# Attention steps with VectorE's work in another order, global keys at a step's front, and large loads issued earlier

### Which function is being tuned?

```python
scores = scale * np.matmul(q, k.transpose(0, 1, 3, 2))
rel = pos[:, None] - pos[None, :]
is_global = pos[None, :] < int(n_global)            # n_global = 8
is_local = (rel >= 0) & (rel < int(n_local))        # n_local = 96
keep = is_global | is_local
scores = scores + bias[None, :, :, :]               # -slope of the head * distance
scores = np.where(keep, scores, -1000000000.0)
a = np.exp(scores - np.max(scores, axis=-1, keepdims=True))
a = a / (np.sum(a, axis=-1, keepdims=True) + 1e-09)
attn_out = np.matmul(a, v)
...
h = x @ w_in                                         # 1536 x 512 @ 512 x 1024
solu = h * softmax(h)
x = layer_norm(solu) * g_ln @ w_out
g = leaky(x @ moe2_w_in, alpha)                      # 512 x 2048
out = g @ moe2_w_out
```

### What was edited?

VectorE's order within a step becomes: maxima, the next bias table (steps 0 to 2), the copy of an output, the copy of transposes, and the reciprocals last. Before, the reciprocals stood ahead of the copy of transposes. The sums get a fifth column, set to 1.0 once, so that the addition and the reciprocal run on five columns. TensorE does the transposes ahead of the values, and the values three steps behind the scores, not four. `glob_keys` moves from the end of a pair's last step to its front. The weights' pieces are split at other steps, and the second piece of the MLP's input one step earlier. The transposes of one half write 84 rows instead of 116. At the start the loads of the first pair wait for the limits; the second pair, the first values and the first weights are issued right behind them, without waiting for the first scores, and the weights are issued two pairs earlier. Two register loads of VectorE move behind the first maxima.

```diff
--- before.py
+++ after.py
@@ -41,13 +41,16 @@
 
 
 
-    LAG_T, LAG_V = 2, 4
+    LAG_T, LAG_V = 2, 3
     ROWS = (BEFORE[0] + GLOB + P) // 2
+    FIRST_ROWS = WIN // 2
     SHIFT = (BEFORE[0] - BEFORE[1]) // 2
 
     ZEROS = 2 * SHIFT
     PLACE = ZEROS + WIN
     DEEP = 4
+
+    SUMS = 5
     RING = 4
     PR = 6
 
@@ -99,9 +102,9 @@
         g_nmx = small("g_nmx", [P, 1])
         g_sum = small("g_sum", [P, 1])
         nmx = small("nmx", [P, RING, 2])
-        rsum = small("rsum", [P, 2, 4])
-        den = small("den", [P, 4])
-        inv = small("inv", [P, 2, 4])
+        rsum = small("rsum", [P, 2, SUMS])
+        den = small("den", [P, SUMS])
+        inv = small("inv", [P, 2, SUMS])
         gcol = small("gcol", [P, K1])
         acol = small("acol", [P, K2])
         b_nmx = small("b_nmx", [P, 2])
@@ -152,12 +155,12 @@
         qT = at("qT", M2 + 12288, [P, DEEP, S])
         sb = at("sb", M2 + 57344, [P, RING, 2, WIN])
         vw = at("vw", M2 + 32768, [P, DEEP, TILES, 2, P])
-        pr = at("pr", M2, [P, 2 * PR * PLACE + ZEROS])
+        pr = at("pr", M2, [P, 2 * PR * PLACE])
 
         pT = at("pT", XH + 16384, [P, 2, 2, 2, 2, P])
         TW = 2 * WIN
-        rel_i = at("rel_i", XH + 16384, [P, 2, TW], i32)
-        far = at("far", XH + 16384 + 2688, [P, TW])
+        rel_i = at("rel_i", XH + 12288, [P, 2, TW], i32)
+        far = at("far", XH + 12288 + 2688, [P, TW])
         bias = at("bias", WK, [P, H, TW])
         kT = at("kT", WK + 10752, [P, DEEP, REG * (TILES + 1)])
         tab = at("tab", M2 + 24576, [P, 3, TW])
@@ -215,7 +218,7 @@
         g_pt_done, g_pt_evac, g_pv_done, g_x_ready = (sem("g_pt_done"), sem("g_pt_evac"), sem("g_pv_done"),
                                                       sem("g_x_ready"))
         iota_done, ident_ready, zeros_ready = sem("iota_done"), sem("ident_ready"), sem("zeros_ready")
-        tab_step, bias_made = sem("tab_step"), sem("bias_made")
+        tab_step, bias_made, sums_set = sem("tab_step"), sem("bias_made"), sem("sums_set")
         glob_ready = sem("glob_ready")
         s_done, max_done, exp_done = sem("s_done"), sem("max_done"), sem("exp_done")
         den_ready, inv_ready, pn_ready = sem("den_ready"), sem("inv_ready"), sem("pn_ready")
@@ -279,21 +282,22 @@
                   .then_inc(arrived[n], 16)
 
             sp.dma_start(lim_i[:, 2:4], n_global.to_broadcast([P, 2])).then_inc(lim_in, 16)
+
+            sp.wait_ge(lim_in, 32)
             for m in range(PER_PAIR):
                 toks = slice(2 * P * m, 2 * P * (m + 1))
                 sp.dma_start(qT[:, 0, toks], q[0, :, toks]).then_inc(first_in[m], 16)
-
-            sp.wait_ge(s_done, 1)
             load_qk(1)
             load_v(0)
-            sp.dma_start(gcol[:, :], g_ln).then_inc(vec_in, 16)
-            sp.dma_start(acol[:, :], alpha).then_inc(vec_in, 16)
+            load_weights(wi_raw, w_in, wi_in, 0)
             for u in range(1, PAIRS):
                 if u + 1 < PAIRS:
                     load_qk(u + 1)
                 load_v(u)
-                if 2 <= u < 2 + PARTS:
-                    load_weights(wi_raw, w_in, wi_in, u - 2)
+                if u < PARTS:
+                    load_weights(wi_raw, w_in, wi_in, u)
+            sp.dma_start(gcol[:, :], g_ln).then_inc(vec_in, 16)
+            sp.dma_start(acol[:, :], alpha).then_inc(vec_in, 16)
             for n in range(PARTS):
                 load_weights(wo_raw, w_out, wo_in, n)
 
@@ -354,8 +358,9 @@
             nc.gpsimd.memset(kT[:, :, 0:REG], 0.0)
             nc.gpsimd.memset(vw[0:BEFORE[0] // 2, :, 0, :, :], 0.0)
 
-            for n in range(2 * PR + 1):
-                last = nc.gpsimd.memset(pr[:, PLACE * n:PLACE * n + ZEROS], 0.0)
+            nc.gpsimd.memset(pr[:, :].rearrange("p (n c) -> p n c", c=PLACE)[:, :, 0:ZEROS], 0.0)
+
+            last = nc.gpsimd.memset(pT[:, :, :, :, :, 0:HALF], 0.0)
             last.then_inc(zeros_ready, 1)
 
             nc.gpsimd.iota(g_key_i[:, :], pattern=[[1, S]], base=0, channel_multiplier=0).then_inc(g_iota_done, 1)
@@ -412,8 +417,8 @@
                 last.then_inc(pn_ready, 1)
 
 
-            IN_AT = {7: 0, 9: 1, 10: 2, 12: 3, 13: 4, 15: 5, 16: 6, 18: 7}
-            X_AT = {19: 0, 21: 1}
+            IN_AT = {5: 0, 7: 1, 9: 2, 11: 3, 13: 4, 14: 5, 16: 6, 17: 7}
+            X_AT = {19: 0, 20: 1}
             for m in range(STEPS):
                 normalise(m)
                 if m in IN_AT:
@@ -492,9 +497,9 @@
                             for c in range(2):
 
                                 rows = slice(HALF * c, HALF * (c + 1))
-                                first = at0 + h + (ZEROS if c == 0 else 0)
-                                last = nc.tensor.transpose(ptps[c][0:ROWS, e, j, h, :],
-                                                           pr[rows, first:first + 2 * ROWS - 1:2], ident[rows, rows])
+                                first, n = ((at0 + h + ZEROS, FIRST_ROWS), (at0 + h, ROWS))[c]
+                                last = nc.tensor.transpose(ptps[c][0:n, e, j, h, :],
+                                                           pr[rows, first:first + 2 * n - 1:2], ident[rows, rows])
                 last.then_inc(t_done, 1)
 
             def values(m):
@@ -597,10 +602,10 @@
 
             for m in range(STEPS):
                 scores(m)
+                if m >= LAG_T:
+                    transposes(m - LAG_T)
                 if m >= LAG_V:
                     values(m - LAG_V)
-                if m >= LAG_T:
-                    transposes(m - LAG_T)
                 if m == STEPS - 2:
 
                     pe.wait_ge(max_done, 4 * m)
@@ -608,7 +613,6 @@
                     up(0, 0, parts=range(0, 2))
                 if m == STEPS - 1:
                     up(0, 0, parts=range(2, 4))
-            values(STEPS - 4)
             transposes(STEPS - 2)
             pe.wait_ge(max_done, 4 * STEPS)
             up(0, 1, parts=range(0, 2))
@@ -702,7 +706,8 @@
             def evac_p0(m):
                 wait(act, pv_done, m - 1)
                 act.wait_ge(t_done, m + 1)
-                nc.scalar.activation(pT[0:ROWS, m % 2, :, :, :, 0:HALF], ptps[0][0:ROWS, :, :, :, :], ACT.Copy)\
+                nc.scalar.activation(pT[0:FIRST_ROWS, m % 2, :, :, :, 0:HALF], ptps[0][0:FIRST_ROWS, :, :, :, :],
+                                     ACT.Copy)\
                     .then_inc(p0_evac, 1)
 
             def evac_x(m):
@@ -728,11 +733,6 @@
                                      ACT.Copy).then_inc(glob_ready, 1)
 
             act.dma_start(lim_i[:, 0:2], n_local.to_broadcast([P, 2])).then_inc(lim_in, 16)
-            for m in range(PER_PAIR):
-                act.dma_start(regions(0)[:, 2 * m:2 * m + 2, GLOB:REG],
-                              k[0, :, 2 * P * m:2 * P * (m + 1)].rearrange("p (t n) -> p t n", n=P))\
-                   .then_inc(first_in[m], 16)
-
             def general_pair(u):
                 act.dma_start(g_q[:, :], q[bass.ds(u, 1), :, :].rearrange("u p n -> p (u n)")).then_inc(g_in, 16)
                 act.dma_start(g_kT[:, :], k[bass.ds(u, 1), :, :].rearrange("u p n -> p (u n)")).then_inc(g_in, 16)
@@ -762,6 +762,11 @@
 
             act.wait_ge(ident_ready, 1)
             nc.scalar.activation(warm[:, :], ident[:, 0:1], ACT.Exp)
+            act.wait_ge(lim_in, 32)
+            for m in range(PER_PAIR):
+                act.dma_start(regions(0)[:, 2 * m:2 * m + 2, GLOB:REG],
+                              k[0, :, 2 * P * m:2 * P * (m + 1)].rearrange("p (t n) -> p t n", n=P))\
+                   .then_inc(first_in[m], 16)
             glob_keys(0)
             act.wait_ge(route_ready, 1)
             with act.If(act.value_load(route[0:1, 0:1], min_val=0, max_val=1) == 1):
@@ -799,10 +804,10 @@
                                          x2ps[m].rearrange("p (k n) -> p k n", k=2), ACT.Copy).then_inc(x2_evac, 1)
 
             for m in range(STEPS):
+                if m % PER_PAIR == PER_PAIR - 1 and m + 1 < STEPS:
+                    glob_keys((m + 1) // PER_PAIR)
                 exps(2 * m)
                 exps(2 * m + 1)
-                if m % PER_PAIR == PER_PAIR - 1 and m + 1 < STEPS:
-                    glob_keys((m + 1) // PER_PAIR)
                 if m >= LAG_T:
                     evac_p0(m - LAG_T)
             evac_x(STEPS - 4)
@@ -1016,16 +1021,16 @@
                 nc.vector.tensor_copy(x_or_spare[:, bass.ds(at_col, 2 * P)], banks[2][:, m % 2, 0:2 * P])\
                     .then_inc(x_ready, 1)
 
+            nc.vector.memset(rsum[:, :, SUMS - 1:SUMS], 1.0).then_inc(sums_set, 1)
             limits()
             tables()
             bias_of(0)
+            dve.wait_ge(sums_set, 1)
             dve.wait_ge(route_ready, 1)
             with dve.If(dve.value_load(route[0:1, 0:1], min_val=0, max_val=1) == 1):
                 general_keys()
                 with dve.Fori(0, B) as b:
                     general_batch(b)
-            keep_x = dve.value_load(route[0:1, 1:2], min_val=0, max_val=1)
```

(14 more changed lines are left out.)

### Where does the old version spend its time?

One profiled execution on the slowest core, in us unless ns is written; L12 is line 12 of the kernel. 1 busy time (PEld: TensorE's weight loads), 2 busy tenths in 40 slices (PEclk: granted clock), 3 DMA queues, 4 the chain that ended last, 5 costly groups with the idle time before them and its releaser, 6 DMA issues.

```text
span 517.8 us, 8513 instructions
## 1 busy us (share of the span) xinstructions
PE 489.3 (95%) x3288; PEld 415.3 (80%) x3288; DVE 260.5 (50%) x690; ACT 142.1 (27%) x362; POOL 184.4 (36%) x271
## 2 busy tenths in 40 slices
PE   5588888899999999999999999999999999999997
PEld 4367666678989898998988888888888888888885
DVE  3567777466867566666254443433433434334331
ACT  1656665434242332424111010021100102101002
POOL 4456777399999402112399900000000000000000
PEclk8578989899999999999999999999999999999999
DMA  2999951006000000036200000002000002000002
GB/s 71 243 245 231 208 177 62 1 1 244 1 2 1 0 2 1 0 91 240 78 0 0 2 0 1 0 1 81 1 0 1 1 0 82 0 1 1 1 0 81
DMA packets 17353, 27.90 MB, mean 54 GB/s; under 512 B 1632, under 2 KB 8352, under 8 KB 17312
## 3 DMA queue, kind: packets, MB, share of 16 engines
q1 hardware_dynamic: 16352, 26.95, 18.8%
q10 hardware_dynamic: 960, 0.39, 0.3%
HBM read 24.20 MB, written 3.15 MB: 53 GB/s over the span
## 4 chain that ended last, share of the span: by engine, by line
PE 82%; DVE 6%; issue 5%; ACT 5%; DMA 1%; POOL 1%; DVEq 0%; ACTq 0%
PE bank L668 25%; PE bank L650 25%; PE bank L554 12%; PE bank L581 11%; ACT pr L697 4%; PE bank L513 3%; PE bank L496 2%; PE bank L479 2%; PE bank L566 2%; DVE den L997 1%; DMA lim_i<-in_n_global 1%; POOL pr L410 1%; DVE stats L1052 1%; DVE solu L1045 1%; ACT eb L777 0%
## 5 line engine op out<-in xcount | busy, mean ns | idle before, releaser
L1132 DVE TENSOR_SCALAR gw<-bank,acol 128x512 f32<-128x512 f32 x48 | 36.0, 750 | 158.8 <-PE bank L650 158.8
L848 ACT ACTIVATE gh<-gw 128x512 fp32r<-128x512 f32 x48 | 30.4, 633 | 216.3 <-DVE gw L1134 216.3
L650 PE MATMUL bank<-xh,w1h 128*128 128x512 f32 x192 | 74.9, 390 | 0.0
L650 PE MATMUL bank<-xl,w1h 128*128 128x512 f32 x192 | 74.7, 389 | 0.0
L650 PE MATMUL bank<-xh,w1l 128*128 128x512 f32 x192 | 74.7, 389 | 0.0
L668 PE MATMUL bank<-w2h,gh 128*128 128x512 f32 x192 | 74.7, 389 | 0.0
L668 PE MATMUL bank<-w2l,gh 128*128 128x512 f32 x192 | 74.7, 389 | 0.0
L668 PE MATMUL bank<-w2h,gl 128*128 128x512 f32 x192 | 74.7, 389 | 0.0
L581 PE MATMUL bank<-lnh,woh 128*128 128x256 f32 x192 | 54.4, 283 | 0.2 <-issue 0.2
L581 PE MATMUL bank<-lnh,wol 128*128 128x256 f32 x192 | 54.3, 283 | 0.0
L581 PE MATMUL bank<-lnl,woh 128*128 128x256 f32 x192 | 54.3, 283 | 0.0
(11 more groups left out here) (101 smaller groups left out, 817.0 us busy)
## 6 DMA issues: line engine op xcount, KB each, us to landing
w_raw<-in_moe_w_in SPq DMA_DIRECT2D x4, 1024.0 KB, 6.7
w_raw<-in_moe_w_out SPq DMA_DIRECT2D x4, 1024.0 KB, 9.6
vw<-in_v SPq DMA_DIRECT2D x8, 384.0 KB
out<-ostg SPq DMA_DIRECT2D x12, 256.0 KB, 2.2
qT<-in_q SPq DMA_DIRECT2D x7, 384.0 KB, 9.4
kT<-in_k SPq DMA_DIRECT2D x7, 384.0 KB, 14.7
wi_raw<-in_moe_w_in SPq DMA_DIRECT2D x4, 512.0 KB, 14.9
wo_raw<-in_moe_w_out SPq DMA_DIRECT2D x4, 512.0 KB, 7.2
```

The costliest lines, as they stand in the source:

```text
L650: last = nc.tensor.matmul(gps[n % 4], w[:, q, kk, P * c:P * (c + 1)], x, start=(kk == 0 and w is w1h and x is hi), stop=(kk == KD - 1 and ...
L848: nc.scalar.activation(gh[n % GRING][:, :], gw[:, n % 2, :], ACT.Copy).then_inc(gh_ready, 1)
L1132: nc.vector.tensor_scalar(dst, src, 0.0, acol[:, f:f + 1], ALU.min, ALU.mult).then_inc(gneg_done, 1)
```

### What were the times without the change?

| what | value |
| --- | --- |
| median of 3 runs | 516.75 us (516.73 to 520.03) |
| the profiled execution's own time | 519.56 us |
| its span in the trace | 517.8 us |
| TensorE (PE) busy in the span | 489.3 us, 95% |
| VectorE (DVE), ScalarE (ACT), GpSimd (POOL) busy in the span | 260.5, 142.1, 184.4 us |
| 20 to 50 us: PE, DVE, ACT, POOL busy | 24.55, 19.79, 18.41, 15.67 us; granted clock 0.73 and 0.74 |
| 50 to 90 us: PE, DVE, ACT, POOL busy | 33.36, 30.21, 25.73, 31.33 us; granted clock 0.91 and 1.00 |
| 110 to 210 us: PE busy | 99.81 of 100 us |
| one step at full clock on PE (at 80 us) | scores 0.80, values 1.09, transposes 1.09 us; scores start to scores start 2.96 us |
| one step on ACT (at 79 us) | exponentials from 79.09 to 80.87 us, then a copy of 0.57 us |

### What was predicted before the run?

Before the first MLP, a loop of maxima, exponentials, sums, reciprocals and copy bounds each step; afterwards TensorE is busy. Gains 9 + 3 + 2.5 + 1 = 15.5 us from 516.75 give 501; predicted 501.5 us, range 495.5 to 509.

### Faster or slower?

Change in run time: -2.7%.

The changed kernel took 504.44 us (median of 4 runs, 502.62 to 505.74) beside 517.85 us for the kernel before in the same comparison: a ratio of 0.9734, with a 95% interval of 0.968 to 0.9787. The profiled execution took 505.74 us, with a span of 503.9 us where it was 517.8. Forecast were 501.5 us, in a range of 495.5 to 509.

The account below looks back on a forecast made before the run.

Parts of the forecast that it names:

- VectorE's copy of the transposes out of the loop: In each step: the 0.68 us copy leaves the loop bounding a step, as VectorE does it while ScalarE computes.
- TensorE is full from the first MLP's start on: From 95.69 us TensorE is busy without a gap that matters, so the gain is what brings that start forward.
- one product by the values less: Behind the first MLP's start: one product by the values less was to give 1 us.
- The steps: Steps before the first MLP: 3.1 to 3.2 us each instead of 3.62, 0.45 us less, 9 us over 20 steps.
- The floor: Lower limit of a step: TensorE's own step, 2.96 us in the table.
- steps with a split: Steps where GpSimd splits (1.54 and 1.9 us of split): a little more than TensorE's own step of 2.96 us.
- Five columns: VectorE's addition for the sums, 0.83 us beside a GpSimd split, would escape that wait; no row shows it.
- The start: Up to the first maximum: limits alone land 2 to 3 us earlier, register loads save about 1; counted 2.5 us.
- Keys and the earlier input piece: Global keys at a step's front and the second input piece one step earlier: about 3 us more.
- The rival: First pair's keys held up behind large loads, ScalarE stalls, clock stays 0.74: near 521 us; no separate chance given.

### Why was the prediction right, and which steps of it missed?

The forecast was 501.5 us by a gain of 15.5 us (516.75 less 15.5 is 501.25). Measured were 504.44 us, and a gain of 13.4 us in time and 13.9 us in span. The main cause is the one named: VectorE's copy of the transposes out of the loop of maxima, exponentials and reciprocals. With the copy alone put back behind the reciprocals, the changed kernel took 511.95 us, 7.5 us more (6.2 us between the profiled spans), and VectorE's wait for the exponentials was back at 16.0 us where it is 4.1. That is a little over half of the gain. Another 4.4 us stand on the new start, the earlier loads and the earlier splits together: with all three as before the kernel took 508.83 us.

The span's 13.9 us, read from the two traces: 1.0 us at the first normalising (16.05 to 15.04 us), 8.0 us in the 21 steps behind it (76.04 to 68.02 us), 2.3 us from the twenty-second normalising to the first MLP (3.60 to 1.33 us), and 2.6 us behind that (422.1 to 419.5 us).

- **TensorE is full from the first MLP's start on, so only that start counts.** Right: it moved from 95.69 to 84.39 us, 11.3 us of 13.9. Behind it one product by the values less gave 1.0 us, as forecast. Another 1.4 us was not forecast: the first twelve matmuls took 4.33 us before and 2.97 us after. In the trace before, the granted clock was 0.50, its lower level, from 97.0 to 100.0 us, and a pair of these matmuls took 1.05 us where it takes 0.62 at the upper level. TensorE had been idle 1.87 us just ahead of them, but that is not shown to be the cause: with the copy alone moved ahead in the kernel before it was idle for 2.00 us there, and the twelve took 2.98 us. So this part may belong to the profiled execution of the kernel before (519.56 us, where the median was 516.75) and not to the change.
- **The steps, forecast at 0.45 us less and 9 us in all.** The size was nearly right (0.38 us and 8.0 us; the stretch has 21 steps, the forecast counted 20), but partly by luck, as it does not fall where the prediction put it. The floor was put at TensorE's own step of 2.96 us, and that was read from a step in which TensorE stood idle for 0.2 us. Where it has no gap, scores follow scores after 2.77 us, before as after; the rows are two of the kernel before and two of the changed one:

```profile
88.03 0.80 PE L479 MATMUL bank<-kT,qT 64*64 64x168 f32 x16 [1.13 <-issue]
90.79 0.80 PE L479 MATMUL bank<-kT,qT 64*64 64x168 f32 x16
...
54.38 0.80 PE L484 MATMUL bank<-kT,qT 64*64 64x168 f32 x16
57.15 0.80 PE L484 MATMUL bank<-kT,qT 64*64 64x168 f32 x16
```

From the first split on, a step without a split took 3.1 to 3.4 us before and takes 2.6 to 2.8 us now, less behind two splits in a row. On the other side, steps with a split were forecast a little above the floor. They had mostly taken 3.80 us; of the ten in this stretch five still do (normalise, split, and an addition on VectorE that waits for the split), four take 3.43 us, which is GpSimd's own work without a gap, and one takes 5.51 us with a pause of TensorE in it. The mean is 3.24 us.
- **Five columns would free the addition from GpSimd's split.** Wrong; the prediction had said that no row shows it. The addition on five columns still takes 1.03 us beside a split's subtraction and 0.17 us without one, and ends as the subtraction ends (34.12 and 34.09 us). The Trainium skill, "VectorE: DVE Perf Modes", section "What auto-detection actually checks", lets a one-source operation within SBUF use two ports where the outermost sizes above one of source and destination are both even or equal; five and five are equal. By the Trainium skill, "SBUF — State Buffer", section "Who interferes with whom", such an operation and one of GpSimd exclude each other for a whole instruction. By that rule an addition on five columns waits for GpSimd as one on four does, and the trace agrees: 1.03 us against 0.17.
- **The start, forecast at 2.5 us.** It gave 1.5 us at the first maximum and 1.0 us at the first normalising. The limits came 1.3 us earlier, not 2 to 3. VectorE's first conversion, of four elements, then took 2.40 us instead of 1.35 and ended at 7.02 us, as GpSimd's last memset did (6.99 us); before it had ended at 7.30 us, with GpSimd's iota (7.27 us). Most of what was left came from the register loads, 1.3 us ahead of the first maxima in the trace before (11.94 to 13.22 us) and now behind them.
- **Keys and the earlier input piece, forecast at 3 us together.** The keys gave nothing that can be told: putting them alone back left the time at 504.0 us. The input piece brought the MLP from 3.60 to 1.33 us behind the twenty-second normalising, 2.3 us; but its split now lies among the 21 steps, in one of 3.43 us where a step without a split takes some 2.7, so by estimate the move is worth about 1.5 us.
- **The rival, large loads that hold up the first pair.** It did not come: the first maximum came 1.5 us earlier, and the granted clock, still 0.67 from 20 to 30 us, was 0.91 from 30 to 50 us where it had been 0.74. The earlier splits need the early loads. With the old loads but the new, earlier splits, GpSimd stood 6.33 us for the first weights and the kernel took 509.87 us.

What the prediction did not see is that the copy's move is not worth the same everywhere. In the kernel before, moved alone, it gave 2.4 us (514.93 beside 517.32 us): the wait for exponentials fell from 14.7 to 3.4 us, but the copy now waited 5.3 us for transposes, with the reciprocals behind it. That wait alone does not explain the small gain. The changed kernel with the values four steps behind and ahead of the transposes had it too (4.9 us from 20 to 82 us, where the changed kernel has 0.5) and took 502.8 us, its first MLP starting at 82.37 us. With the keys put back as well it was 5.5 us, and the MLP started at 84.34 us, where it starts at 84.39 us in the changed kernel; that kernel took 506.79 us (505.93 to 507.77), of which 1.0 us is the product by the values behind that start.

Bias tables made in steps 0 to 2 gave 1.4 us more (513.55 us). From there to the changed kernel with old start, loads and splits (508.83 us) it is 4.7 us. One of these is the product by the values; the rest is shared by keys, TensorE's order, five columns and 84 rows. Undoing keys and order in the changed kernel did not delay the MLP, so they are unlikely to be what the copy needs; the five columns, the 84 rows and the new start and loads with only the copy moved were not tried, and what the copy needs stays open. The traces also hold pauses of TensorE of up to 2.7 us at places that differ from kernel to kernel, so differences of 2 us between single traces prove little.

### What carries over to other kernels?

Work that an engine does inside a loop of dependent engines belongs where that engine waits anyway; look for a wait in front of one group (14.7 us for exponentials) and a movable group of the same size (13.5 us of copies). Do not count on the full wait: the same move gave 2.4 us in the kernel before and 7.5 us in the changed one, and no single neighbour of it was shown to make the difference, so try it where it is to stand, by itself and by putting it back alone. Read a floor from a step in which the engine has no gap: here it was 2.77 us and not 2.96. Move a consumer forward only with its load: splits two steps earlier without earlier weights turned into a wait of 6.33 us.

### What did the runs show of the hardware that was not expected?

TensorE paused within one group of matmuls, with no semaphore wait between them: 1.93 us at 41.83 us in the changed kernel, and 2.65 us in the changed kernel with the values four steps behind and ahead of the transposes, in these rows:

```profile
54.95 0.43 PE L518 MATMUL bank<-pT,vw 116*64 116x128 f32 x3
...
58.03 1.65 PE L518 MATMUL bank<-pT,vw 116*64 116x128 f32 x13 [2.65 <-issue]
```

In that stretch (53 to 60 us) the data queue's packets took 99% of 16 engines' time and 3 packets of instructions were moved; that the pause is a wait for instructions is an argument, not shown. Full queues alone don't bring it: kernels that differ only in order had such pauses at other places, and with the copy behind the reciprocals there was none up to the MLP's start, with the queues as full (a share of 1.06 from 16 to 50 us). The pauses may be part of why repeated times spread over 3 us for the changed kernel and 6 us with the values first, but over 0.3 us with the copy behind; no run shows it.
